# Two networks behind an attention matrix: six pairs of 502-token halves in place of seven of 432, with y one group behind h and the turns reordered

### What does this kernel compute?

```python
qn = q / (norm(q, axis=tokens) + 1e-6); kn = k / (norm(k, axis=tokens) + 1e-6)
a = softmax(kn.T @ qn / tau)          # 256 x 256, over 6016 tokens
x = v @ a                             # 6016 x 256
h = x @ w_in                          # 6016 x 2048
y = maximum(0.01 * h, h) @ w_out      # 6016 x 256
out = (sigmoid(y @ w_gate) * (y @ w_val)) @ w_out2   # inner 1536
```

### What was edited?

The pairs become six, five of 2x502 and one of 2x498 tokens. The places of split h and value blocks become two in place of three: h takes them by turns, the values have one, freed block by block. The y products of an h group are done one group later, not two. At a turn, the low halves of three inputs from v and of three from y move from VectorE to GpSimd, and the order on ScalarE, VectorE and TensorE is another; the last output products of a pair stand between the two parts of the next pair's second h group. In the first stage and the first pair the sums of v and the first group's weight sums move from GpSimd to VectorE, and the splits of w_in, of v and of the weight groups are ordered anew. The last pair's output is stored in four parts. Parts of the diff that only move buffers or rename counters are left out here.

```diff
 BANK = 512
-PAIRS = 7
-HALF_MAX = 432
+PAIRS = 6
+HALF_MAX = 502
 CHUNK = 2
 KQ_SLOTS = 6
 RING = 4
-G_SLOTS = 3
+G_SLOTS = 2
 EARLY = 2
-IN_EARLY = 4
+
 WARM_START, WARM_NORM, WARM_SOFTMAX, WARM_TURN = 6, 4, 12, 6
 
...
         if kind == "gate":
             continue
         if kind == "value":
-            place = [n for n in range(G_SLOTS) if p == LAST or n != G_SLOT["h", p + 1, 0]][k % 2]
-        elif p == 0 and k < G_SLOTS:
-            place = k
-        elif k == 0:
-            place = G_SLOT["h", p - 1, HG - 3]
-        elif k <= 2:
-            place = G_SLOT["value", p - 1, GG - 3 + k]
+            place = 1
         else:
-            place = G_SLOT["h", p, k - 3]
+            place = k % G_SLOTS
         G_SLOT[kind, p, k], G_BEFORE[kind, p, k] = place, at_place[place]
         at_place[place] = (kind, p, k)
 
...
+        PIECES_BY = ((0,), (1,), (2, 3, 4), (5, 6, 7), (8, 9, 10), (11, 12, 13), (), ())
+
+
+        V_DVE, V_POOL = (0, 1, 3, 5), (2, 4, 6)
+
...
+        Y_HI, Y_DVE, Y_POOL = (0, 3, 1, 2, 6, 4, 5), (0, 6, 4, 5), (3, 1, 2)
...
+        def y_source(p, m, prep_of):
+            c, j = {0: (0, 0), 4: (1, 0), 6: (1, 1)}.get(m, (0, 0))
+            return z(c, j, p) if m in (0, 4, 6) else prep[:, prep_of[m], 0:HALVES[p]]
+
+        Y_PREP = {1: 2, 2: 0, 3: 1, 5: 1}
...
-            sp.wait_ge(out_first, 2 * PAIRS)
-            sp.wait_ge(out_second, 2 * PAIRS)
             n = HALVES[LAST]
-            sp.dma_start(columns(out, LAST),
-                         second[:, 0:4 * n].rearrange("p (c n) -> p c n", c=CB)).then_inc(out_stored, 16)
-            sp.wait_ge(out_stored, 16 * PAIRS)
+            for bank, (c, j) in enumerate(O_BANKS):
+                sp.wait_ge(out_second if bank % 2 else out_first, 2 * LAST + bank // 2 + 1)
+                sp.dma_start(columns(out, LAST)[:, c, j * n:(j + 1) * n],
+                             second[:, (2 * c + j) * n:(2 * c + j + 1) * n]).then_inc(out_stored, 16)
+            sp.wait_ge(out_stored, 16 * (LAST + 4))
...
+            def v_lo(p, m):
                 n = HALVES[p]
-                v11, v12, v21, v22 = (v_raw(p, c, j) for c in range(2) for j in range(2))
-                t1, t2, t4 = (prep[:, m, 0:n] for m in range(3))
-                if which == 0:
-                    pool.wait_ge(v_in, 16 * (p + 1))
-                    nc.gpsimd.tensor_tensor(t1, v12, v11, ALU.subtract).then_inc(v_sums, 1)
-                elif which == 1:
-                    pool.wait_ge(v_sums, 4 * p + 1)
-                    nc.gpsimd.tensor_tensor(t2, v22, t1, ALU.subtract).then_inc(v_sums, 1)
-                elif which == 2:
-                    nc.gpsimd.tensor_tensor(v12, v22, v12, ALU.subtract).then_inc(v_sums, 1)
-                else:
-                    pool.wait_ge(v_sums, 4 * p + 2)
-                    nc.gpsimd.tensor_tensor(t4, v21, t2, ALU.subtract).then_inc(v_sums, 1)
+                source = {2: v_raw(p, 0, 1), 4: v_raw(p, 1, 0), 6: v_raw(p, 1, 1)}[m]
+                pool.wait_ge(v_hi, 7 * p + m + 1)
+                nc.gpsimd.tensor_tensor(vx[:, 1, m, 0:n], source, vx[:, 0, m, 0:n].bitcast(F32),
+                                        ALU.subtract).then_inc(v_split_pool, 1)
+
+            def y_lo(p, m):
+                n = HALVES[p]
+                pool.wait_ge(y_hi, 7 * p + Y_HI.index(m) + 1)
+                nc.gpsimd.tensor_tensor(yx[:, 1, m, 0:n], y_source(p, m, Y_PREP), yx[:, 0, m, 0:n].bitcast(F32),
+                                        ALU.subtract).then_inc(y_split_pool, 1)
...
-            pool.wait_ge(split_used, SPLIT)
-            for which in range(4):
-                v_sums_(0, which)
-            for k in range(HG):
+            for k in range(1, HG):
                 slot_sums_(("h", 0, k))
-            slot_sums_(("gate", 0, 0))
-            slot_sums_(("value", 0, 0))
-            for p in range(LAST):
-                for b in range(4):
-                    g_lo(("h", p + 1, 0), b)
+            for j in range(2):
+                slot_sums_(("gate", 0, j))
+                slot_sums_(("value", 0, j))
+            for p in range(PAIRS):
+                if p < LAST:
+                    for m in V_POOL:
+                        v_lo(p + 1, m)
+                for m in Y_POOL:
+                    y_lo(p, m)
+                if p < LAST:
+                    for b in range(4):
+                        g_lo(("h", p + 1, 0), b)
                 if p == 0:
-                    for j in range(1, GG):
+                    for j in range(2, GG):
                         slot_sums_(("gate", 0, j))
                         slot_sums_(("value", 0, j))
...
-                if b == 0:
+                if j > 0:
+                    act.wait_ge(o_mm, 4 * ((GG - 1) * p + j - 1) + b + 1)
+                elif b == 0:
                     group_place_free(group)
                 act.wait_ge(p_done, 4 * (GG * p + j) + b + 1)
                 nc.scalar.activation(g_block(group, b, 0), block_tile(group, b), ACT.Copy).then_inc(p_hi_done, 1)
...
             act.wait_ge(consts, 2)
             nc.scalar.activation(unread[:, 0:1], ones[:, 0:1], ACT.Sqrt)
-            for n in range(EARLY):
-                split_w_in(n)
             act.wait_ge(split_used, SPLIT)
...
                 nc.scalar.activation(s_low[:, c, :], ps[:, LOW + c, 0:C], ACT.Copy).then_inc(low_copied, 1)
+            v_hi_(0, 0)
             act.wait_ge(norm_mm, 1)
             nc.scalar.activation(norm[:, :], ps[:, NORM, 0:2 * CB], ACT.Sqrt).then_inc(norm_root, 1)
             nc.scalar.activation(unread[:, 1:2], ones[:, 0:1], ACT.Exp)
-            for n in range(EARLY, IN_EARLY):
+            for n in range(EARLY):
                 split_w_in(n)
             for c in range(CB):
                 act.wait_ge(att_step, RK + 2 + 2 * c)
                 nc.scalar.activation(e[:, c, :], e[:, c, :], ACT.Exp, bias=negmax[:, c:c + 1],
                                      accum_out=esum[:, c:c + 1]).then_inc(e_done, 1)
+            v_hi_(0, 1)
             for d in range(CB):
                 act.wait_ge(eT_mm, d + 1)
                 nc.scalar.activation(eT_hi[:, d, :], ps[:, ET[d], 0:C], ACT.Copy).then_inc(eT_hi_done, 1)
-            for n in range(IN_EARLY, IN_EARLY + 2):
-                split_w_in(n)
-            for m in range(4):
-                v_hi_(0, m)
-            for n in range(IN_EARLY + 2, len(IN_PIECES)):
-                split_w_in(n)
+            split_w_in(2)
+            split_w_in(3)
             act.wait_ge(att_step, E_SCALE)
             W_copy(0)
+            v_hi_(0, 2)
             W_copy(1)
...
+            split_w_in(4)
+            split_w_in(5)
+            W_copy(2)
+            slot_hi_(("h", 0, 0))
+            v_hi_(0, 3)
+            W_copy(3)
+            split_w_in(6)
+            W_copy(4)
+            split_w_in(7)
+            s1_copy(("h", 0, 0))
             for m in range(4, 7):
                 v_hi_(0, m)
-            W_copy(2)
-            slot_hi_(("h", 0, 0))
-            W_copy(3)
-            W_copy(4)
             W_copy(5)
             slot_hi_(("h", 0, 1))
+            g_evict(("h", 0, 0), 0)
+            W_copy(6)
+            for b in range(1, 4):
+                g_evict(("h", 0, 0), b)
+            W_copy(7)
+            s1_copy(("h", 0, 1))
+            slot_hi_(("h", 0, 2))
+            piece_hi_(0)
+            g_evict(("h", 0, 1), 0)
+            slot_hi_(("h", 0, 3))
+            piece_hi_(1)
+            for b in range(1, 4):
+                g_evict(("h", 0, 1), b)
 
...
+                if p < LAST:
+                    v_hi_(p + 1, 0)
+                    v_hi_(p + 1, 1)
+                y_hi_(p, 0)
+                if p < LAST:
+                    for m in range(2, 6):
                         v_hi_(p + 1, m)
-                y_hi_(p, 0)
                 y12_copy(p)
-                for m in range(1, 5):
+                if p < LAST:
+                    v_hi_(p + 1, 6)
+                for m in Y_HI[1:6]:
                     y_hi_(p, m)
                 if p < LAST:
                     s1_copy(("h", p + 1, 0))
                 y_hi_(p, 5)
-                y_hi_(p, 6)
                 if p < LAST:
                     for b in range(4):
                         g_evict(("h", p + 1, 0), b)
...
                 if p < LAST:
-                    ahead = ("h", p + 1, 1)
-                    s1_copy(ahead)
-                    p_hi(("value", p, GG - 1), 2)
-                    g_evict(ahead, 0)
-                    p_hi(("value", p, GG - 1), 3)
-                    for b in range(1, 4):
-                        g_evict(ahead, b)
-                else:
-                    p_hi(("value", p, GG - 1), 2)
-                    p_hi(("value", p, GG - 1), 3)
+                    s1_copy(("h", p + 1, 1))
+                p_hi(("value", p, GG - 1), 2)
+                p_hi(("value", p, GG - 1), 3)
                 out_copy(p, 0)
                 out_copy(p, 2)
+                if p < LAST:
```

(164 more changed lines are left out.)

99 lines of the change are left out of this document (57 added, 42 removed).

### What did one profiled run look like?

One profiled execution on the slowest core, in us unless ns is written; L12 is line 12 of the kernel. 1 busy time (PEld: TensorE's weight loads), 2 busy tenths in 40 slices (PEclk: granted clock), 3 DMA queues, 4 the chain that ended last, 5 costly groups with the idle time before them and its releaser, 6 DMA issues.

```text
span 1156.2 us, 15648 instructions
## 1 busy us (share of the span) xinstructions
PE 1117.4 (97%) x5644; PEld 1044.1 (90%) x5644; DVE 866.1 (75%) x1484; ACT 590.1 (51%) x1143; POOL 108.3 (9%) x137
## 2 busy tenths in 40 slices
PE   9989989999999999999999999999999999999997
PEld 8878878899889999899998999989999989999897
DVE  6878879975777857777667877678775777865876
ACT  8866664545643455534555435564454544444442
POOL 6560134200000000100001000010000010000000
PEclk9989999999999999999999999999999999999999
DMA  9534615453244432343433343414444143432330
GB/s 332 208 133 167 237 60 179 164 212 127 82 146 155 159 126 96 128 149 138 157 115 109 132 156 128 154 67 160 142 150 151 64 160 130 158 127 96 128 128 30
DMA packets 31933, 163.02 MB, mean 141 GB/s; under 512 B 3440, under 2 KB 3440, under 8 KB 31856
## 3 DMA queue, kind: packets, MB, share of 16 engines
q1 hardware_dynamic: 31856, 162.02, 40.2%
HBM read 137.50 MB, written 24.51 MB: 140 GB/s over the span
## 4 chain that ended last, share of the span: by engine, by line
PE 79%; DVE 8%; ACT 6%; issue 2%; POOL 1%; DVEq 0%; ACTq 0%
PE ps L1006 27%; PE ps L1008 26%; PE ps L1007 26%; ACT gp L560 2%; DVE u L808 1%; DVE u L802 1%; ACT ring L622 1%; ACT second L568 1%; DVE ring L876 1%; DVE second L814 1%; ACT s L528 1%; ACT blocks L568 1%; DVE blocks L814 1%; DVE second L853 1%; ACT blocks L580 0%
## 5 line engine op out<-in xcount | busy, mean ns | idle before, releaser
L1006 PE MATMUL ps<-yx,ring 128*128 128x432 f32 (+1 forms) x588 | 215.7, 367 | 19.0 <-ACT second L568 6.7
L1007 PE MATMUL ps<-yx,ring 128*128 128x432 f32 (+1 forms) x588 | 211.2, 359 | 0.0
L1008 PE MATMUL ps<-yx,ring 128*128 128x432 f32 (+1 forms) x588 | 210.5, 358 | 0.0
L841 DVE TENSOR_TENSOR gp<-blocks,gp 128x432 fp32r<-128x432 f32 (+1 forms) x200 | 119.6, 607 | 63.9 <-ACT blocks L568 63.1
L587 ACT ACTIVATE gp<-second 128x432 fp32r<-128x432 f32 (+1 forms) x168 | 93.0, 561 | 142.2 <-DVE second L853 142.1
L802 DVE TENSOR_TENSOR u<-ps,s 128x432 f32<-128x432 f32 (+1 forms) x140 | 84.5, 604 | 106.2 <-PE ps L1008 78.6
L1006 PE MATMUL ps<-gp,wo_hi 128*128 128x432 f32 (+1 forms) x448 | 160.5, 358 | 1.1 <-DVE gp L841 1.1
L1008 PE MATMUL ps<-gp,wo_hi 128*128 128x432 f32 (+1 forms) x448 | 159.9, 357 | 0.0
L1007 PE MATMUL ps<-gp,wo_lo 128*128 128x432 f32 (+1 forms) x448 | 159.7, 356 | 0.0
L1006 PE MATMUL ps<-vx,ring 128*128 128x432 f32 (+1 forms) x392 | 144.5, 369 | 8.0 <-DVE u L808 3.5
L560 ACT ACTIVATE gp<-blocks 128x432 fp32r<-128x432 f32 (+1 forms) x150 | 83.7, 558 | 129.3 <-DVE blocks L814 107.6
(11 more groups left out here) (121 smaller groups left out, 1870.1 us busy)
## 6 DMA issues: line engine op xcount, KB each, us to landing
ring<-weight_slots SPq DMA_DIRECT2D x120, 896.0 KB, 4.5
weight_slots<-ring SPq DMA_DIRECT2D x20, 896.0 KB, 4.4
kq<-in_kq_dram SPq DMA_DIRECT2D x23, 512.0 KB, 5.4
second<-in_v_dram SPq DMA_DIRECT2D x6, 864.0 KB, 6.2
out_dram<-second SPq DMA_DIRECT2D x6, 864.0 KB, 3.5
piece<-in_w_out_dram SPq DMA_DIRECT2D x14, 256.0 KB, 3.2
raw<-in_w_gv_dram SPq DMA_DIRECT2D x12, 256.0 KB, 4.5
w_in_raw<-in_w_in_dram SPq DMA_DIRECT2D x2, 1024.0 KB, 10.7
```

What stands on the lines that cost most here:

```text
L841: nc.vector.tensor_tensor(g_block(group, b, 1), block_tile(group, b), g_block(group, b, 0).bitcast(F32), ALU.subtract).then_inc(g_split, 1)
L1006: nc.tensor.matmul(acc, w_h, x_h, start=start, stop=False, skip_group_check=more)
L1007: nc.tensor.matmul(acc, w_l, x_h, start=False, stop=False, skip_group_check=more)
L1008: return nc.tensor.matmul(acc, w_h, x_l, start=False, stop=stop, skip_group_check=more)
```

### How fast was the old version?

| what | value |
|---|---|
| median of 3 runs | 1158.04 us (1157.87 to 1159.73) |
| profiled execution, its own time | 1158.03 us |
| its span in the trace | 1156.2 us |
| mean granted clock of TensorE | 0.996 of full speed |
| TensorE matmuls busy | 1117.4 us (97%), 5644 matmuls |
| VectorE busy | 866.1 us (75%) |
| ScalarE busy | 590.1 us (51%) |
| GpSimd busy | 108.3 us (9%) |
| device memory | 140 GB/s over the span |

### Did it help?

Change in run time: +0.48%.

The changed kernel takes 1164.08 us (median of 8 runs, 1161.06 to 1166.0), the kernel before 1158.12 us (8 runs): a ratio of 1.0048, 95% interval 1.0036 to 1.006. It is slower by half a per cent, where 2% faster was forecast.

A forecast was written before the change was run, and what follows sets the result against it. TensorE was taken to bound the kernel. Gains of 12.5 + 2.4 + 5 + 4 + 1 = 25 us, taken as 22, gave 1136 us, 8 in 10 between 1124 and 1147.

The forecast's parts named there:

- the 12.5 us from cheaper matmuls: TensorE's matmuls: each carries about 16.7 ns besides its columns, so six pairs take 12.5 us less than seven.
- the 7.4 us from one turn fewer and five shorter ones: TensorE's idle time at pair turns: one turn fewer gives 2.4 us, the five left about 1 us each.
- the 3 us that the forecast had held back: Whole kernel: the gains summed to 25 us, but the forecast took only 22.
- the 5 us from shorter turns: The five turns left: low halves on GpSimd and earlier splits of v take about 1 us from each.
- The first pair gives 4 us: TensorE's losses in the first pair, 3.2 and 6.1 us in two stretches: its new order gives 4 us back.
- The end gives 1 us: The 6.9 us TensorE idles at the end: four stores in place of one may save 1 us.
- The other side: 48 h groups each wait about 0.6 us for low halves, 29 us in all, about 1163 us; chance of slower 0.09.

### Why was the prediction wrong?

It forecast 1136 us and the kernel took 1164.08. Of the 25 us of gains in its sum, the 12.5 us from cheaper matmuls were not there, and the 7.4 us from one turn fewer and five shorter ones became a loss of 8.4 us (three steady pairs lose 24.6 us besides their matmuls, where four lost 16.2). These are about 29 us; the first pair, which gave some 2 us less than was forecast, and the 3 us that the forecast had held back nearly cancel, and the sum comes to the 28 us by which it was off.

**The main cause of the slower time is the turn between pairs: the sum u3 comes too late there, and after the wait for it the granted clock drops.** VectorE makes u3, and the next pair's first h group waits for it in the middle of its seven products. In both kernels u3 stands in VectorE's order behind low halves and the last sum of y. Before, VectorE started the first sum of y 3.97 us ahead of the next pair's first product, and TensorE waited 0.16 us for u3. After, it starts 1.45 us ahead of it. TensorE waits 1.38 us for u3, 0.26 us for the next sum and 1.26 us for ScalarE, and behind that fourteen or so matmuls run at the granted clock's lower level, 1.2 GHz: 0.42 us apart where 0.229 is usual, 2.7 us in all. From one pair's first gate group to the next one's it is 181.0 us, of which 756 x 228.6 ns = 172.8 us are matmuls and 8.2 us are lost. Before, it was 152.7 us, with 148.6 us of matmuls and 4.1 us lost. With only the order at that turn changed on VectorE and ScalarE, so that the sums for the next h group come first, the kernel takes 1149.73 us, 14.4 us less than the change and 0.7% less than the kernel before: the wait for u3 is gone, the clock stays up there, and a pair takes 177.6 us.

What makes u3 late is shown in part. VectorE's two low halves of v, ahead of the first sum of y, take 1.06 and 1.77 us while GpSimd reads, not 0.67; with GpSimd held back the first sum starts 2.57 us ahead, and 8.4 of the 14.4 us are back. Two other things are read from the traces and not tested alone: with y one group behind, 42 y matmuls (10.4 us) cover the turn in place of 60 (11.8 us), and VectorE idles for 1.17 us until ScalarE, which makes three high halves for GpSimd's part first, has made the one that it needs.

Step by step:

- **A matmul carries a fixed 16.7 ns besides its columns, so one pair fewer saves 12.5 us.** This is the term of the sum that was mis-sized: it saved nothing. Matmuls of 502 columns start 228.6 ns apart, not 225.9, those of 498 226.2, not 224.2. All pairs are 756 x (5 x 228.6 + 226.2) = 1035.1 us after and 756 x (6 x 196.6 + 188.9) = 1034.6 us before. I took the part over the columns from one size (196.7 ns at 432) and saw it borne out by six matmuls of 512. It is real, but not one number: with matmuls alone on the chip it was 15 to 21 ns at most sizes and 15.6 and 37.5 ns for the same 502 columns from two tiles. Here 2.7 ns over 3780 matmuls and 2.0 over 756 are 11.7 us. With this term at nought the forecast would have read 1148 us. That the kernel with the turn mended takes 1149.73 us is in part luck: the 5 us from shorter turns are not in it, and more came from one turn fewer, the first pair and the end.
- **One turn fewer saves 2.4 us, and each of five others about 1 us.** This is the step that failed most. The first half was too small, since a pair before lost 4.1 us, not the 2.4 us of idle time alone: the step behind each wait is longer too (0.27 us in place of 0.20). The second half had the wrong sign. Each inner turn costs 4.1 us more, and even with the turn mended a pair loses 4.8 us. The forecast added up VectorE's work and took three low halves off it; it didn't ask when u3 gets its place in VectorE's order, or what VectorE's remaining low halves cost while GpSimd reads. Putting the three from v back on VectorE did not help either: they then met GpSimd's low halves of y ahead of u3, TensorE waited 3.51 us, and the kernel took 1171.15 us.
- **GpSimd's part in it.** With GpSimd held back until VectorE's own low halves are done, these take 0.68 us, the wait for u3 is 0.9 us, the clock stays up at two of four inner turns and the kernel takes 1155.69 us. So 8.4 us can be had by ending the overlap alone, where the mended order gives 14.4. The Trainium skill, in "SBUF — State Buffer", section "Who interferes with whom", says that a VectorE instruction with two inputs in SBUF contends with a GpSimd instruction that reads SBUF. The trace agrees: 1.06 and 1.77 us beside GpSimd, 0.67 without it, and the sums that have one input in PSUM kept their 0.67 us beside GpSimd. It also shows how: at all five turns, each of the two lengthened low halves ends 0.53 or 0.54 us behind the end of one of GpSimd's, and GpSimd's second takes 1.71 to 1.73 us where it takes about 1.3 with VectorE held off. So the two engines took turns here, an instruction at a time.
- **The size of the tiles is not what made the turn dear.** Seven pairs of 432 in the new order take 1177.14 us, with the same wait for u3 (1.23 us), slow matmuls behind it, and 156.9 us from pair to pair in place of 152.7.
- **The first pair gives 4 us.** It gave about 1.8. The first gate group starts 10.9 us later than before, where 381 matmuls longer by 32 ns are 12.2 us, so 1.3 us are won; 0.5 us more come by the second pair's. Both stretches hold a turn, and its loss hides most of the gain: with the turn mended they give 2.7 and 2.2 us, about what was forecast. That it comes of the new order isn't shown: with seven pairs of 432 in that order the first gate group starts 3.4 us later than before. The long waits on VectorE stayed: 3.24 us in the second h group, where there were 1.64 and 1.26 us before, and 3.12 us at the last y products, where there was 1.12 us, each with slow matmuls behind it.
- **The end gives 1 us.** About right, 1.5 us: the last matmul ends 4.6 us before the end of the span before and 3.1 us after.
- **The other side: y one group behind makes each h group wait 0.6 us.** It did not happen. Between the first value group of a steady pair and the next turn TensorE has no wait in the list but 0.41 us ahead of the last y products. The kernel came to nearly the 1163 us that the forecast had named for this case, but by another way, so the match is luck.

### What carries over to other kernels?

Before an operation is moved off an engine, look at what waits for that engine, where in its order the awaited sum stands and when the engine gets there: here 1.4 us of waiting for one sum cost 3.4 us at each turn, because the slow clock came on top. An operation moved to another engine can lengthen those that stay: here two low halves went from 0.67 us each to 1.06 and 1.77 us. Look for instructions that lengthen beside each other, and see what stands behind them. A cost that is read from one tile size should not be carried to another as a constant: time the new size itself, in the layout that it will have.

### What did the runs show of the hardware?

- fp32r matmuls of 416 to 512 columns with new weights each time came on average no closer than their columns at 2.4 GHz plus 15 ns, with every other engine idle. The Trainium skill, in "TensorE: Matmul & The Clock Gate", section "Wait — 56ns, not 53.3ns?", gives about 2.5 ns for warm back-to-back matmuls, and its example is bf16; no run here has that case, and for fp32r the measured 15 to 21 ns hold.
- The same 502 columns took 246.7 ns from one tile, and 224.8 and 226.8 ns from two others. VectorE and ScalarE at work beside them changed no row of 416 to 502 columns by more than 0.3 ns. In the slow stretch behind a turn (351.41 to 356.85 us) the step at 502 columns is 418.4 ns, which is the columns alone at 1.2 GHz, with nothing besides.
- A VectorE low half with both inputs in SBUF took 0.67 us alone and 1.06 to 1.77 us beside GpSimd, and each of the ten lengthened ones at the turns ended 0.53 or 0.54 us behind the end of a GpSimd low half: it ran when GpSimd's was through.
- A stall of 3.1 us at the same place of the first pair was followed by slow matmuls at once in one trace (the change, at 149.46 us) and only 1.4 us later in another (with the mended turn, from 151.81 us on), and the same turn kept or lost the fast clock within one run (with GpSimd held back). Such a loss can't be read off one stall.
